# Two-layer block kernel on one core: last projection as seven block products, result stored as columns by tokens

### What is the reference?

```python
x = _attn_ref(q, k, v, mem_k, mem_v)          # (B, H, S, D) -> (B, S, 512)
x = _moe_ref(x, w_in, g_ln, w_sg, b_sg, w_out)

def _moe2_ref(x, w_in, conv_w, w_out):        # x (2, 768, 512), w_in (512, 1024), w_out (1024, 512)
    h = np.maximum(x @ w_in, 0.0)
    hp = np.concatenate([zeros(B, 1, 1024), h, zeros(B, 1, 1024)], axis=1)
    conv_out = np.zeros_like(h)
    for k in range(3):
        conv_out += conv_w[k][None, None, :] * hp[:, k:k + S, :]
    gate = 1.0 / (1.0 + np.exp(-conv_out))
    return (h * gate @ w_out).astype(np.float32)
```

### What does the change do?

The last projection is computed transposed, as output columns by tokens, in 2 x 2 blocks: A has the 512 output columns (two halves of 256) against the 1,024 features (two halves of 512), and B has the features against the batches (b11 and b21 are the halves of batch 0, b12 and b22 those of batch 1). Eight block products become seven, in the order of `PRODUCTS`, each of four tiles of 128 columns by 384 tokens over four blocks of features (48 matmuls). GpSimd forms the sums S1 to S4 of weight blocks and the sums T1 and T3, VectorE forms T2 and T4; ScalarE writes the high part of each sum and VectorE the low part. Results are collected from PSUM by ScalarE (first and third product) and VectorE (the others), and GpSimd adds two of the intermediate sums. The block b12 is kept whole in fp32 and gets no high and low part. The output is stored in 16 pieces of 128 columns by 384 tokens and transposed on the host after the launch.

```diff
--- before.py
+++ after.py
@@ -58,10 +58,21 @@
 B_WO = B_VS + 2 * B * KT
 B_W2 = B_WO + 2 * B * KT
 NH2 = B * FT
-
-
-PIECES = [(b, it, 0, DM) for b in range(B) for it in range(ST)][:-1] + \
-    [(B - 1, ST - 1, 0, DM // 2), (B - 1, ST - 1, DM // 2, DM)]
+FH = FT // 2
+NH = DM // 2
+MH = NH // P
+FULL = range(FT, FT + FH)
+
+
+def split_count(w):
+
+    return w + 1 if w < FT else FT if w in FULL else w + 1 - FH
+
+
+PRODUCTS = ("a11 b11", "a12 b21", "s1 t1", "s4 b22", "s2 t2", "s3 t3", "a22 t4")
+TILES = [(m, half) for m in range(MH) for half in range(2)]
+NT = len(TILES)
+AT_PRODUCT = {name.split()[-1]: q for q, name in enumerate(PRODUCTS)}
 
 
 QK_RING, V_RING, A_RING, M_RING = 2, 2, 3, 4
@@ -162,7 +173,9 @@
         y_r = at("y_r", R_B, [P, B, 2, KT, S], F32R)
         x_f = at("x_f", R_D, [P, KT, B * S], F32)
         hg0_r = at("hg0_r", R_A, [P, 2, FT, S], F32R)
-        hg1a_r = at("hg1a_r", R_B, [P, 2, FT // 2, S], F32R)
+        b12_f = at("b12_f", R_B, [P, FH, S], F32)
+        t2_f = at("t2_f", R_B + 12 * KB, [P, FH, S], F32)
+        t13_r = at("t13_r", R_B + 24 * KB, [P, 2, FH, S], F32R)
         hg1b_r = at("hg1b_r", R_D, [P, 2, FT // 2, S], F32R)
 
 
@@ -196,7 +209,13 @@
         R_FIRST = R_3 + 16 * KB
         raws = [at(f"raw{i}", (R_RAW, R_RAW + 2 * KB, R_BS + 4 * KB)[i] if i < 3 else R_FIRST + 2 * KB * (i - 3),
                    [P, CH], F32) for i in range(N_RAW)]
-        ob = at("ob", R_RAW, [P, 2, DM], F32)
+        s_r = [at(f"s{i}_r", (R_2, R_3)[i // 2] + 8 * KB * (i % 2), [P, 2, FH, NH], F32R) for i in range(4)]
+        s_f = [at(f"s{i}_f", (R_2, R_3)[i // 2] + 8 * KB * (i % 2) + 4 * KB, [P, FH, NH], F32) for i in range(4)]
+        c21_sb = at("c21_sb", R_U, [P, NT, TB], F32)
+        c22_sb = at("c22_sb", R_BS, [P, NT, TB], F32)
+        c12_sb = [at(f"c12_sb{i}", R_U + 6 * KB if i < 2 else R_3 + 32 * KB, [P, 2, TB], F32)[:, i % 2, :]
+                  for i in range(NT)]
+        c11_sb = at("c11_sb", R_RAW, [P, 2, TB], F32)
 
 
         ends = {"attention": R_VL + 19 * KB, "all": R_MISC}
@@ -264,7 +283,22 @@
 
             if b == 0:
                 return hg0_r[:, part, f, :]
-            return (hg1a_r if f < FT // 2 else hg1b_r)[:, part, f % (FT // 2), :]
+            return hg1b_r[:, part, f - FH, :]
+
+        def a_blk(name, part):
+
+            if name[0] == "s":
+                return s_r[int(name[1]) - 1][:, part, :, :]
+            n0, f0 = (int(name[1]) - 1) * NH, (int(name[2]) - 1) * FH
+            return o2_r[part][:, f0:f0 + FH, n0:n0 + NH]
+
+        def b_blk(name, part):
+
+            if name in ("b11", "t2"):
+                return hg0_r[:, part, 0:FH, :]
+            if name in ("b21", "t4"):
+                return hg0_r[:, part, FH:FT, :]
+            return (hg1b_r if name == "b22" else t13_r)[:, part, :, :]
 
         def sem(name):
             return ctx.enter_context(nc.semaphore(name))
@@ -326,8 +360,26 @@
         gated_h = sem("gated_h")
         hg_hi = sem("hg_hi")
         hg_lo = sem("hg_lo")
...
         dve_step = sem("dve_step")
         pool_step = sem("pool_step")
 
@@ -406,12 +458,23 @@
                     sp.wait_ge(attended, NU)
                     sp.dma_start(b_bc[:, :], b_sg.broadcast_to([P, S])).then_inc(vectors_in, 16)
                 load_chunk(j)
-            for i, (b, it, c0, c1) in enumerate(PIECES):
-                sp.wait_ge(out_ready, i + 1)
-                sp.dma_start(out[b, it * P:(it + 1) * P, c0:c1], ob[:, i % 2, c0:c1])\
-                    .then_inc(out_done[i % 2], 16)
+            def store(ready, i, n, b, src, done):
+                m, half = TILES[i]
+                sp.wait_ge(ready, i + 1)
+                sp.dma_start(out[n * NH + m * P:n * NH + (m + 1) * P, b, half * TB:(half + 1) * TB], src)\
+                    .then_inc(done, 16)
+
+            for i in range(NT):
+                store(c11_ready, i, 0, 0, c11_sb[:, i % 2, :], c11_done[i % 2])
+            for i in range(NT):
+                store(c12_ready, i, 0, 1, c12_sb[i], out_done)
+            for i in range(NT):
+                store(c22_ready, i, 1, 1, c22_sb[:, i, :], out_done)
+            for i in range(NT):
+                store(c21_ready, i, 1, 0, c21_sb[:, i, :], out_done)
             for i in range(2):
-                sp.wait_ge(out_done[i], 16 * len(PIECES[i::2]))
+                sp.wait_ge(c11_done[i], 16 * NT // 2)
+            sp.wait_ge(out_done, 16 * 3 * NT)
 
 
         @block.tensor
@@ -624,14 +687,35 @@
 
 
             pe.wait_ge(w_lo, N_CHUNK)
-            for i, (b, it, c0, c1) in enumerate(PIECES):
-                k = B_W2 + i
-                pe.wait_ge(hg_lo, FT * (b + 1))
-                pe.wait_ge(free_b, min(k - 3, B_W2))
-                if i > 3:
-                    pe.wait_ge(out_ready, i - 3)
-                product(4 + k % 4, P, c1 - c0, lambda h, t: hg_r(b, h, t)[:, it * P:(it + 1) * P],
-                        lambda h, t: o2_r[h][:, t, c0:c1], FT).then_inc(tile_b, 1)
+            for q, name in enumerate(PRODUCTS):
+                a, b = name.split()
+                if a[0] == "s":
+                    pe.wait_ge(s_lo[int(a[1]) - 1], 1)
+                if b[0] != "t":
+                    pe.wait_ge(hg_lo, split_count(NH2 - 1) if b == "b22" else FT)
+
+                def low_ready(t):
+                    pe.wait_ge(t_lo[int(b[1]) - 1], t // 2 + 1)
+
+                for i, (m, half) in enumerate(TILES):
+                    bank = (4, 0)[q % 2] + i
+                    if q == 0:
+                        pe.wait_ge(free_b, B_W2 - NT + i + 1)
+                    elif q == 1:
+                        pe.wait_ge(free_a, 2 * NH2 - NT + i + 1)
+                    elif q == 2:
+                        pe.wait_ge(p1_kept, i + 1)
+                    elif q == 3:
+                        pe.wait_ge(c11_ready, i + 1)
+                    elif q == 4:
+                        pe.wait_ge(p5_kept, i + 1)
+                    elif q == 5:
+                        pe.wait_ge(p3_kept, i + 1)
+                    else:
+                        pe.wait_ge(p6_added, i + 1)
+                    product(bank, P, TB, lambda h, t: a_blk(a, h)[:, t, m * P:(m + 1) * P],
+                            lambda h, t: b_blk(b, h)[:, t, half * TB:(half + 1) * TB], FH,
+                            low_ready if b[0] == "t" and i == 0 else None).then_inc(tile_p, 1)
 
 
         @block.vector
@@ -832,10 +916,10 @@
                 h = hw[:, w % 3, 1:S + 1]
                 dve.wait_ge(gate_ok, w + 1)
                 c = conv[w % 3][:, :]
-                nc.vector.tensor_tensor(c, h, c, ALU.mult).then_inc(gated_h, 1)
+                nc.vector.tensor_tensor(b12_f[:, w - FT, :] if w in FULL else c, h, c, ALU.mult).then_inc(gated_h, 1)
 
             def hg_lo_part(w):
-                dve.wait_ge(hg_hi, w + 1)
+                dve.wait_ge(hg_hi, split_count(w))
                 hi = hg_r(w // FT, 0, w % FT)
                 nc.vector.tensor_tensor(hg_r(w // FT, 1, w % FT), conv[w % 3][:, :], f32(hi),
                                         ALU.subtract).then_inc(hg_lo, 1)
@@ -847,12 +931,101 @@
             for w in range(NH2 + 2):
                 if w < NH2:
                     taps(w)
-                if w >= 2:
+                if w >= 2 and w - 2 not in FULL:
                     hg_lo_part(w - 2)
                 if 1 <= w <= NH2:
                     apply_gate(w - 1)
                 if w in SPLIT_H2:
                     split_lo(dve, SPLIT_H2[w])
+
+            def two(h):
+                return slice(2 * h, 2 * h + 2)
+
+            def t_low(i, h):
+                src = b12_f if i == 3 else t2_f
+                name = f"t{i}"
+                dve.wait_ge(t_hi[i - 1], h + 1)
+                nc.vector.tensor_tensor(b_blk(name, 1)[:, two(h), :], src[:, two(h), :],
+                                        f32(b_blk(name, 0)[:, two(h), :]), ALU.subtract).then_inc(t_lo[i - 1], 1)
+
+            def s_low(i):
+                dve.wait_ge(s_hi[i - 1], 1)
+                if i == 1:
+                    dve.wait_ge(s_full[1], 1)
+                if i == 2:
+                    dve.wait_ge(s4_begun, 1)
+                nc.vector.tensor_tensor(s_r[i - 1][:, 1, :, :], s_f[i - 1][:, :, :], f32(s_r[i - 1][:, 0, :, :]),
+                                        ALU.subtract).then_inc(s_lo[i - 1], 1)
+
+            def t_sum(i, h):
+
+                name = "b22" if i == 2 else "b21"
+                dve.wait_ge(t_lo[i // 2 - 1], h + 1)
+                dst = t2_f[:, two(h), :]
+                link(nc.vector.tensor_tensor(dst, f32(b_blk(name, 0)[:, two(h), :]), dst, ALU.subtract))
+                nc.vector.tensor_tensor(dst, dst, f32(b_blk(name, 1)[:, two(h), :]), ALU.add)\
+                    .then_inc(t_full[i - 1], 1)
+
+            def from_psum(q, i, kept, dst, signal):
+                dve.wait_ge(tile_p, NT * q + i + 1)
```

(184 more changed lines are left out.)

### Where does the old version spend its time?

The page is one execution under the profiler, slowest core; times in us unless marked ns, Lnnn a source line. Parts: engine busy times, 40 slices in busy tenths (PEclk is TensorE's granted clock), DMA queues, the critical chain, the costliest instruction groups (busy, mean ns, idle before and its releaser), DMA issues.

```text
span 332.8 us, 6329 instructions
## 1 busy us (share of the span) xinstructions
PE 324.1 (97%) x2551; PEld 297.3 (89%) x2551; DVE 175.1 (53%) x262; ACT 159.9 (48%) x428; POOL 114.3 (34%) x127
## 2 busy tenths in 40 slices
PE   8788999999999999999999999999999999999996
PEld 5567888888889999999999999999999988888886
DVE  2866444444764579844534343899999970000000
ACT  4659977666657560000022224988888851010101
POOL 1426845334467877733268880000000000000000
PEclk9999999999999999999999999999999999999999
DMA  7988856712130001110002220121110002110101
GB/s 252 306 237 261 291 163 199 215 49 60 41 111 2 0 0 42 54 32 2 0 32 65 63 85 11 33 63 32 33 33 0 2 0 82 46 63 32 65 32 64
DMA packets 10893, 26.26 MB, mean 79 GB/s; under 512 B 1512, under 2 KB 1776, under 8 KB 10864
## 3 DMA queue, kind: packets, MB, share of 16 engines
q1 hardware_dynamic: 10856, 25.85, 25.2%
q10 hardware_dynamic: 8, 0.01, 0.0%
HBM read 22.70 MB, written 3.15 MB: 78 GB/s over the span
## 4 chain that ended last, share of the span: by engine, by line
PE 91%; ACT 5%; DVE 2%; DMA 1%; issue 0%; SPq 0%; ACTq 0%
PE psum L426 84%; PE psum L544 3%; ACT a_sb L892 3%; PE psum L493 2%; PE psum L528 2%; DMA qk_sb<-qk 1%; ACT a_sb L881 1%; PE psum L477 1%; DVE negmax L657 1%; DVE at_sb L707 0%; DVE wv_r L369 0%; DVE a_sb L688 0%; ACT bias L864 0%; ACT wv_r L358 0%; ACT x_f L912 0%
## 5 line engine op out<-in xcount | busy, mean ns | idle before, releaser
L426 PE MATMUL psum<-y_r,i_hi 128*128 128x384 f32 x256 | 64.9, 334 | 0.0
L426 PE MATMUL psum<-sg_r,vn_r 128*128 128x384 f32 x288 | 50.1, 334 | 0.0
L426 PEld LDWEIGHTS psum<-sg_r,vn_r 128*128 128x128 f32 x288 | 49.9, 188 | 0.0
L426 PEld LDWEIGHTS psum<-y_r,i_hi 128*128 128x128 f32 x256 | 46.3, 188 | 0.0
L426 PE MATMUL psum<-y_r,i_lo 128*128 128x384 f32 x128 | 42.8, 334 | 0.0
L1053 ACT ACTIVATE y_r<-yw 128x384 fp32r<-128x384 f32 x16 | 8.4, 527 | 65.4 <-DVE yw L815 65.4
L426 PE MATMUL psum<-wv_r,x_r 128*128 128x512 f32 x144 | 35.6, 395 | 1.8 <-DVE x_r L716 1.3
L426 PE MATMUL psum<-x_r,wu_r 128*128 128x384 f32 x192 | 35.9, 340 | 0.0
L426 PEld LDWEIGHTS psum<-x_r,wu_r 128*128 128x128 f32 x192 | 33.0, 188 | 1.0
L1136 POOL TENSOR_TENSOR a_sb<-a_sb,rinv 128x384 f32<-128x384 f32 (+1 forms) x23 | 19.0, 846 | 43.0 <-DVE rinv L700 43.0
L426 PEld LDWEIGHTS psum<-wv_r,x_r 128*128 128x128 f32 x144 | 26.6, 188 | 8.0 <-DVE x_r L716 1.1
(11 more groups left out here) (100 smaller groups left out, 556.9 us busy)
## 6 DMA issues: line engine op xcount, KB each, us to landing
raw<-weights SPq DMA_DIRECT2D x37, 256.0 KB, 2.7
qk_sb<-qk SPq DMA_DIRECT2D x11, 640.0 KB, 5.1
v_sb<-v_win SPq DMA_DIRECT2D x12, 384.0 KB, 5.2
result<-ob SPq DMA_DIRECT2D x11, 256.0 KB, 2.0
qk_sb<-qk SPq DMA_DIRECT2D x2, 320.0 KB, 3.1
b_bc<-b_sg SPq DMA_DIRECT2D x1, 384.0 KB, 3.9
result<-ob SPq DMA_DIRECT2D x2, 128.0 KB, 1.7
mask_in<-masks ACTq DMA_DIRECT2D x1, 6.5 KB
```

The costliest lines, as they stand in the source:

```text
L426: last = nc.tensor.matmul(psum[0:m, bank, 0:n], stat(a, t), mov(b, t), start=(t == 0 and i == 0), stop=(t == tiles - 1 and i == 2))
```

### How long did it take before?

| what | before |
|---|---|
| median of 3 executions | 335.42 us (334.79 to 339.71) |
| the profiled execution: own time, span | 334.63 us, 332.8 us |
| TensorE busy, share of the span | 324.1 us, 97% |
| VectorE busy | 175.1 us, 53% |
| ScalarE busy | 159.9 us, 48% |
| GpSimd busy | 114.3 us, 34% |
| TensorE in the chain that ended last | 91% |
| granted TensorE clock, mean | 1.0 |

### Faster or slower?

The edit cost 9.7% of the run time.

| what | before | after |
|---|---|---|
| median | 336.76 us (4 runs, 334.79 to 339.71) | 367.16 us (4 runs, 366.11 to 370.75) |
| ratio to before | | 1.097 (95% interval 1.0925 to 1.1023) |
| span of the profiled execution | 332.8 us | 368.9 us |
| VectorE busy | 175.1 us | 254.2 us |
| GpSimd busy | 114.3 us | 202.5 us |

The kernel became some 30 us slower. The ratio is taken over executions in the fast state alone, and so it is larger than the quotient of the two medians. The page of the changed kernel shows where in its 40 slices (9.2 us each): TensorE stands still in slices 32 and 33, and its granted clock falls there and in slices 34 and 36.

What follows compares the result with a forecast made beforehand. TensorE was taken to bound the kernel's end; of 7.0 us less work, waits for sums left 1 to 3.5 us, the last product ending at 326.5 to 329 against 330.2. Forecast 333 us, range 329 to 338.5.

Steps and rivals of the forecast that it cites:

- TensorE's saving: Last projection on TensorE: 336 matmuls of 384 columns take 58.5 us in place of 65.5, 7.0 us less work.
- The chain to the third product: Third product waits for T3 pieces (273 us), S1 (280), S2 (284.6), S1's low part (near 286): a 4.5 us wait.
- VectorE's own sums: VectorE in the last projection, from S1's low part to T4's: about 35 us, ending at 319 to 321.5 us.
- The way to the other side: GpSimd and VectorE slow each other, also in the windows; last product starts 8 us later: 340 us, chance 0.14.

### Why was the prediction wrong?

The prediction was 333 us (329 to 338.5), within 2% of the kernel before; the kernel took 367.16 us against 336.76, 10% more.

**The main cause.** GpSimd's additions, which read SBUF, and VectorE's operations on two inputs in SBUF took turns: each waited until the other's was over. A tap of 768 elements took up to 2.60 us in place of 1.02, an operation on 1,536 elements up to 3.9 in place of 1.75, and GpSimd's additions of 1,024 elements up to 3.8 in place of 2.34. The step of the prediction that failed is this one: its sum used durations measured with mostly one engine at work, and so put the mutual slowing at nothing. With each of GpSimd's additions replaced by two fills (a fill writes a constant and reads nothing), and with all signals in place, the kernel took 332.40 us, and VectorE's durations were those of before. With only one fill for nearly every sum, and GpSimd all but idle, it took 327.98 us, only 4.4 less; so the loss is the turns and not the mere length of GpSimd's chain.

The Trainium skill has this in "SBUF — State Buffer", section "Who interferes with whom": a VectorE instruction with two SBUF inputs contends with a GpSimd instruction that reads SBUF, not with one that only writes. The Trainium skill adds in the same page, section "Summary: rules for kernel authors", that the second of the two to issue blocks until the first is done. The traces agree: the tap took 2.60 us beside an addition, 0.81 us of it behind the addition's end, and 1.02 us beside fills.

**TensorE's saving: right.** 336 matmuls of 384 columns against 264 of 512 and 48 of 256 were put at 7.0 us less. The kernel with GpSimd's sums reduced to one fill each had no pause of TensorE in the projection, and its span was 6.8 us below that of the kernel before (326.0 against 332.8).

**The chain to the third product: right in order, wrong in every duration.** The prediction had the third product wait for GpSimd's sums of activations T3, then its sums of weights S1 and S2, then the low part of S1 on VectorE, and start near 286 us or earlier. That chain is the one that set the start, but at 309.35 us, after 23.7 us of waiting. The windows ahead were taken to be unchanged or quicker, as VectorE has four low parts less there; GpSimd's additions slowed them, and the last low part of the windows ended at 293.5 us in place of 275.0, where some 4 us are the late start of the `h` stage in the profiled execution, which the change did not cause. S1 and S2 were summed at 2.3 us for 1,024 elements, 11.6 us for five additions; they took from 289.67 to 305.80, 16.1 us. The low part of S1 was put at 1.2 us and took 3.4. With two fills for each addition the third product started at 284.28 us, within the 284 to 286 of the sum; the fills of S1 and S2 were there some 1.5 us shorter than the sum's additions.

**VectorE's own sums: the size was right only without GpSimd's additions.** The prediction put some 35 us of work on VectorE between the low part of S1 and that of T4, the last sum. In the run with two fills for each addition it took from 284.2 to 318.2 us, 34 us, as forecast. In the changed kernel it took from 309.3 to 358.3 us, 49 us.

**How the loss is made up.** From the kernel with two fills for each addition to the changed kernel the span grows from 330.8 to 368.9 us, 38.1. Of that, 3.8 us arose ahead of the `h` stage (202.23 against 198.48 us) and do not belong to the change. From there to the start of the third product it takes 21.3 us more (107.1 against 85.8), and from that start to the end 13.0 us more (59.6 against 46.5). With GpSimd's additions taken out of the windows alone, the kernel took 351.87 us, 15.3 below the changed kernel.

**The way to the other side: named, and priced too low.** The prediction gave "GpSimd and VectorE slow each other" as its strongest rival, at 340 us and 0.14. It priced the slowing as a mark-up of 8 us. Rows of the kernel before already showed turns, in an earlier stage (first VectorE, then GpSimd; an addition of 384 elements with two inputs in SBUF, and a cast with one):

```profile
130.38 1.33 DVE L803 CAST gated_r<-u_x 128x384 fp32r<-128x384 f32 x1
...
140.46 0.91 DVE L798 TENSOR_TENSOR u_x<-tmp,u_x 128x384 f32<-128x384 f32 x1
141.41 0.36 DVE L803 CAST gated_r<-u_x 128x384 fp32r<-128x384 f32 x1
...
143.58 0.56 DVE L798 TENSOR_TENSOR u_x<-tmp,u_x 128x384 f32<-128x384 f32 x1
```

```profile
129.88 1.61 POOL L369 TENSOR_TENSOR wo_r<-raw,wo_r 128x512 fp32r<-128x512 f32 x1
...
139.67 1.29 POOL L369 TENSOR_TENSOR wo_r<-raw,wo_r 128x512 fp32r<-128x512 f32 x1
```

The addition at 140.46 us starts while GpSimd's runs, to 140.96, and ends 0.41 us after it: 0.91 us in place of 0.56. The cast at 130.38 us ends 0.22 us after GpSimd's addition: 1.33 us in place of 0.36. So in this kernel a cast with one input in SBUF took turns too. The additions of 558 ns from which the prediction took its rate read one input out of PSUM.

What the turns cost can be read in VectorE's busy time: 254.2 us against 215.3 with two fills for each addition, 38.9 us more, where GpSimd's additions would take about 57 by themselves (an estimate: 16 of 768 elements at 1.7 us, 10 of 1,024 at 2.34, 8 of 384 at 0.85). VectorE had hardly any idle time to take that up: it was busy 14.9 of the 15 us from 245 to 260. With all 34 additions on VectorE and GpSimd idle, the complete kernel took 354.56 us, 12.6 less than with both.

**The clock.** TensorE's granted clock was 1.0 up to the wait of 23.7 us, 0.50 from 295 to 313 us, which is 1.2 GHz in place of 2.4, and 1.0 again from 315. Behind the wait of 5.5 us it was 0.50 once more, from 325.8 to 330 us. The 48 matmuls of the third product took 11.03 us, and of the fourth 11.29, against 8.60 for a later one. That is some 5 us of TensorE's time; how much of it reached the end was not isolated, since later products waited for VectorE all the same.

### What carries over to other kernels?

Before work is given to GpSimd beside a full VectorE, look at where the operands lie: if GpSimd reads SBUF and VectorE's operations have two inputs there, add the durations up as on one engine. VectorE was the quicker one here, with 1.23 us for an addition of 1,024 elements against 2.34 on GpSimd. Fewer matmuls bring a gain only as far as the sums around them fit into idle time; here 7 us of TensorE's time were to be had, and with all sums on VectorE the kernel took 70 us more of VectorE's time (245.5 us busy against 175.1). A kernel in which one engine's operations are replaced by fills of about the same length tells contention from length in one run.

### What did the runs show of the hardware?

A short pause was dear for TensorE. In the kernel with two fills for each of GpSimd's additions it waited 2.44 us, and the granted clock behind the pause was lower, in the table of stretches (after the length: busy us and count of TensorE, weight loads, VectorE, ScalarE, GpSimd; granted clock; share of the transfer engines, GB/s):

```profile
281.80:284.20 2.40, 0.05 (x1) 0.00 (x0) 1.20 (x2) 0.00 (x0) 2.23 (x4) 1.00 0.00 0
284.20:286.00 1.80, 1.72 (x5) 1.72 (x6) 1.77 (x3) 0.00 (x0) 1.69 (x3) 0.54 0.03 9
286.00:288.00 2.00, 2.00 (x8) 2.00 (x8) 2.00 (x2) 0.27 (x1) 1.94 (x3) 0.56 0.00 0
288.00:290.00 2.00, 2.00 (x14) 2.00 (x13) 2.00 (x3) 2.00 (x2) 1.89 (x4) 1.00 0.48 174
```

The 48 matmuls of that product took 10.19 us against 8.60 at full clock, so 2.4 us of waiting cost some 4: close to the 4.4 us by which the kernel without the pause was faster. A wait of 1.18 us in the changed kernel, at 346.72, was followed by 48 matmuls in 8.60 us, at the granted clock of 1.0.

A fill of 768 elements on GpSimd took 0.74 us and one of 1,024 took 0.95, also while VectorE was busy, and slowed none of its operations of 768 or 1,536 elements: each of their groups kept a mean between 950 and 1,020 ns or between 1,746 and 1,758 ns.
